# Attention, dense layer and mixture of experts in one kernel: other places for a scatter, pads and row loads, half contractions for the sixth tile, column-tiled last logits

## The edit

GpSimd scatters block 4 after six of the eight parts of the first expert's weights (before: after all eight), and block 5 after three parts of the next expert's first four (before: after four); the semaphore that tells of them is raised after the fourth in both. The three pads on ScalarE's queue move from ahead of `store_y(0)` to behind `xg_high(3)`. SyncE loads only the row number of tile 3 ahead of its turn, and that of each next tile behind the turn of the one before. Tile 5 goes through `expert_up_woven` (both output halves over the first half of the contraction, then both over the second), not through the loop's `expert_up`. The logits of blocks 4 and 5 are taken by `x1_logT` and `x1_pick`, as those of blocks 0 to 3 are, and `x1_logits` is gone; for block 5 the intermediate lies in `relu`. SyncE waits for the logits of block 4 ahead of two weight loads.

```diff
--- before.py
+++ after.py
@@ -126,7 +126,6 @@
         isfirst = const("isfirst")
         bias = const("bias")
         noise_sb = const("noise").rearrange("p (t e) -> p t e", e=E)
-        wg = const("wg").rearrange("p (n e) -> p n e", e=2 * E)
         pick = const("pick")
 
         def wg_tile(n):
@@ -360,6 +359,10 @@
 
             return (par + 1 + s) % RING
 
+        def logT_of(i, par):
+
+            return logT[ring_of(par, 1)] if i < NB else relu
+
         def ring_uses(w3, base, s):
 
             return w3 + (base + s) // RING + 1
@@ -456,6 +459,7 @@
 
             load_expert(0, range(2))
             turn_rows(NB - 2)
+            sp.wait_ge(logits_ready, TB * (NB - 1))
             load_expert(0, range(2, 4))
             sp.wait_ge(scattered, SCATTERS * KNOWN)
             sp.wait_ge(x1_turned, 16 * TB * (NB - 1))
@@ -498,7 +502,7 @@
             for p in range(PADS):
                 pad(p)
             sp.wait_ge(row_ready, 1)
-            rows = [row_of(g) for g in range(EARLY, 2 * EARLY)]
+            rows = [row_of(EARLY)]
             for n in range(2):
                 sp.wait_ge(scattered_late[n], SCATTERS)
             sp.wait_ge(spare_stored, 16)
@@ -506,6 +510,8 @@
                 for p in range((0, 2, 3)[g - EARLY], g - EARLY + 2):
                     sp.wait_ge(padded[p], 16)
                 turn_x(g, rows[g - EARLY])
+                if g + 1 < 2 * EARLY:
+                    rows.append(row_of(g + 1))
             for s in range(2):
                 turn_half(EARLY, s, first=True)
             for p in range(EARLY + 1, E):
@@ -598,7 +604,8 @@
                         pool.wait_ge(ex_taken, SUB // NARROW * (8 * (p - 1) + c + 1))
                         load_expert(p + 1, c // 2)
                 pool.wait_ge(ex_taken, SUB // NARROW * (8 * (p - 1) + parts[-1] + 1))
-                pool.sem_inc(ex_up_ready if parts[-1] < 4 else ex_down_ready, 1)
+                if parts[-1] % 4 == 3:
+                    pool.sem_inc(ex_up_ready if parts[-1] < 4 else ex_down_ready, 1)
 
             def split_first(c):
                 if c % 2 == 0:
@@ -612,13 +619,15 @@
                     last.then_inc(first_taken, 1)
 
             for c in range(8):
+                if c == 6:
+                    scatter(NB - 2, 0)
                 split_first(c)
             pool.wait_ge(first_taken, 8 * SUB // NARROW)
             pool.sem_inc(ex_up_ready, 1)
             pool.sem_inc(ex_down_ready, 1)
-            scatter(NB - 2, 0)
-            split_expert(1, range(4))
+            split_expert(1, range(3))
             scatter(NB - 1, 1)
+            split_expert(1, range(3, 4))
             pool.wait_ge(places_ready, 1)
             pool.wait_ge(scattered_late[1], SCATTERS)
             split_expert(1, range(4, 8))
@@ -697,8 +706,11 @@
             def take_logT(i, par):
 
                 act.wait_ge(logT_in_psum, i)
-                act.wait_ge(probs_turned, 16 * TB * i)
-                nc.scalar.copy(logT[ring_of(par, 1)][:], ps[:, ATT + 1, 0:TOK]).then_inc(logT_ready, 1)
+                if i < NB:
+                    act.wait_ge(probs_turned, 16 * TB * i)
+                else:
+                    act.wait_ge(g_done, NF * NB)
+                nc.scalar.copy(logT_of(i, par)[:], ps[:, ATT + 1, 0:TOK]).then_inc(logT_ready, 1)
 
             def softplus(b):
                 act.wait_ge(gate_step, GATE_STEPS * b + 3)
@@ -779,7 +791,7 @@
                     if gate:
                         if f == 0:
                             take_x1T(i)
-                        if f == 1 and attend:
+                        if f == 1:
                             take_logT(i, par)
                         if f == SOFTPLUS_AT[not attend]:
                             softplus(i - 1)
@@ -809,6 +821,7 @@
             act.wait_ge(const_loaded, 16)
             each_block(act, layer_block)
             take_x1T(NB)
+            take_logT(NB, 0)
             hidden_half(0)
             xg_high_half(1, 0)
             hidden_half(1)
@@ -818,12 +831,8 @@
             hidden(1)
             xg_high(2)
             weight_ratio(NB - 1)
+            experts = [act.value_load(order_tab[0:1, p:p + 1], min_val=0, max_val=E - 1) for p in range(PADS, E)]
             hidden_high(1)
-            experts = [act.value_load(order_tab[0:1, p:p + 1], min_val=0, max_val=E - 1) for p in range(PADS, E)]
-            act.wait_ge(pads_ready, 1)
-            for p in range(PADS, E):
-                row = act.value_load(pad_row[0:1, bass.ds(experts[p - PADS], 1)], min_val=0, max_val=(E - 1) * CAP + N)
-                act.dma_start(xs[bass.ds(row, P), :], zero_tile[:].bitcast(U16)).then_inc(padded[p], 16)
             store_y(0)
             hidden(2)
             act.wait_ge(ys_cleared, 16 * (T - TB))
@@ -831,6 +840,10 @@
             hidden_high_half(1)
             store_y(1)
             xg_high(3)
+            act.wait_ge(pads_ready, 1)
+            for p in range(PADS, E):
+                row = act.value_load(pad_row[0:1, bass.ds(experts[p - PADS], 1)], min_val=0, max_val=(E - 1) * CAP + N)
+                act.dma_start(xs[bass.ds(row, P), :], zero_tile[:].bitcast(U16)).then_inc(padded[p], 16)
 
             def halve(g, first=False):
 
@@ -1530,14 +1543,6 @@
                         last.then_inc(acc_ready, 1)
                 last.then_inc(g2_done, 1)
 
-            def x1_logits(b, t, bank):
-                pe.wait_ge(x1a_ready, 2 * b + 2)
-                pe.wait_ge(x1d_ready, b + 1)
-                for n in range(KD):
-                    last = nc.tensor.matmul(ps[:, bank, GATE_COL + t * 2 * E:GATE_COL + (t + 1) * 2 * E], x1T[:, n, t * P:(t + 1) * P], wg[:, n, :],
-                                            start=(n == 0), stop=(n == KD - 1))
-                last.then_inc(logits_ready, 1)
-
             def x1_logT(b):
 
                 pe.wait_ge(x1a_ready, 2 * b + 2)
@@ -1550,7 +1555,7 @@
                 pe.wait_ge(logT_ready, b + 1)
                 for t in range(TB):
                     last = nc.tensor.matmul(ps[:, bank, GATE_COL + t * 2 * E:GATE_COL + (t + 1) * 2 * E],
-                                            logT[ring_of(par, 1)][:, t * P:(t + 1) * P], pick, start=True, stop=True)
+                                            logT_of(b + 1, par)[:, t * P:(t + 1) * P], pick, start=True, stop=True)
                 last.then_inc(logits_ready, TB)
 
             def ranks(b, bank):
@@ -1664,22 +1669,14 @@
                     if gate and f == 1:
                         if i > 1:
                             pe.wait_ge(slots_ready, i - 1)
-                        if attend:
-                            x1_logT(i - 1)
-                        else:
-                            x1_logits(i - 1, 0, ATT)
+                        x1_logT(i - 1)
                     if gate and f == 2:
-                        if attend:
-                            x1_pick(i - 1, par, ATT)
-                        else:
-                            x1_logits(i - 1, 2, ATT)
+                        x1_pick(i - 1, par, ATT)
                     if f > 0:
                         down(i, f - 1, first)
                     elif not first:
                         down(i - 1, NF - 1, False)
                     if gate:
-                        if f == 1 and not attend:
-                            x1_logits(i - 1, 1, ATT)
                         if f == RANKS_AT[not attend]:
                             if attend:
                                 pe.wait_ge(xl_ready, TB * i + 2 * TB)
@@ -1706,9 +1703,9 @@
             down(NB - 1, NF - 1, False)
             pe.wait_ge(g_done, NF * NB)
             up_half(0, 1, 0, range(0, 2)).then_inc(up_pair, 1)
-            for t in range(TB):
-                x1_logits(NB - 1, t, ATT)
+            x1_logT(NB - 1)
             up_half(0, 1, 0, range(2, 4)).then_inc(eh_ready, 1)
+            x1_pick(NB - 1, 0, ATT)
             pe.wait_ge(h_half, 1)
             pe.wait_ge(xgh_half, 1)
             pe.wait_ge(xgl_half, 1)
@@ -1727,7 +1724,9 @@
             pe.wait_ge(tab_ready, 1)
             expert_up_woven(EARLY)
             expert_up_woven(EARLY + 1, turned=True)
-            with pe.Fori(EARLY + 2, GL - 2) as g:
+            expert_up_woven(EARLY + 2, turned=True)
+            expert_down(EARLY)
+            with pe.Fori(EARLY + 3, GL - 2) as g:
                 expert_up(g, turned=True, tell=True)
                 expert_down(g - 2)
             expert_up(GL - 2, turned=True, tell=True)
```

## The computation

```python
x = attention(q, k, v)                     # chunks of 64, softmax; (2304, 512)
h = x @ w_in                               # (512, 2048)
x = (h * clip(h + 3, 0, 6) / 6) @ w_out    # (2304, 512)
noisy = x @ w_gate + log1p(exp(x @ w_noise)) * noise
top2 = the two largest of the 8 noisy logits; weights = softmax of those two
for e in range(8):                         # experts, w1 (512, 1024), w2 (1024, 512)
    out[tokens of e] += weight * (relu(x[tokens of e] @ w1[e]) @ w2[e])
```

## The kernel as it stood

| | |
|---|---|
| time, median of 3 runs | 971.36 us (970.45 to 971.9) |
| the profiled execution's own time | 972.26 us |
| its span | 970.5 us |
| busy: TensorE / VectorE / ScalarE / GpSimd | 97% / 55% / 34% / 52% |
| share of the chain that ended last: TensorE / GpSimd / VectorE | 88% / 4% / 3% |
| granted TensorE clock, mean | 0.991 |

### Its profile

How to read it: one execution, slowest core, us unless ns; L and a number is a source line. 1 busy time by engine, 2 the same in 40 slices (tenths; PEclk the granted TensorE clock), 3 DMA queues, 4 the chain that set the end, 5 groups by cost and what they waited for, 6 DMA issues and landing times.

```text
span 970.5 us, 18409 instructions
## 1 busy us (share of the span) xinstructions
PE 942.9 (97%) x5794; PEld 831.8 (86%) x5795; DVE 535.7 (55%) x949; ACT 331.8 (34%) x470; POOL 499.9 (52%) x715
## 2 busy tenths in 40 slices
PE   6999999999999999999999999999999999999994
PEld 5999999999999999999876888888888888888883
DVE  5555556555556556573666765555555455454446
ACT  3532333243342342332323433333333333333332
POOL 6992000100200200498628988888898888703363
PEclk9999999999999999999999999999999999999997
DMA  8622232442352243664467668676677765347968
GB/s 333 250 93 76 67 119 85 100 142 77 100 151 78 88 131 99 182 198 154 130 207 162 173 173 178 177 170 168 172 180 173 188 169 112 86 97 148 199 195 304
DMA packets 200232, 147.58 MB, mean 152 GB/s; under 512 B 166256, under 2 KB 166256, under 8 KB 200176
## 3 DMA queue, kind: packets, MB, share of 16 engines
q1 hardware_dynamic: 181264, 90.73, 37.1%
q0 software_dynamic: 12288, 44.05, 14.5%
q10 hardware_dynamic: 6624, 12.06, 3.5%
HBM read 65.81 MB, written 40.63 MB: 110 GB/s over the span
## 4 chain that ended last, share of the span: by engine, by line
PE 88%; POOL 4%; DVE 3%; DMA 1%; issue 1%; ACT 1%; ACTq 1%; DVEq 0%; SPq 0%; POOLq 0%
PE ps L1496 24%; PE ps L1654 24%; PE ps L1509 18%; PE ps L1523 12%; PE ps L1527 6%; POOL W L611 3%; POOL W L608 1%; PE ps L1465 1%; PE ps L1444 1%; DVE y_lo L1431 1%; DMA EXraw<-in_w 1%; POOL routed_x L558 0%; DMA routed_x<-x_halves,slot_blk 0%; PE ps L1473 0%; DMA QKV<-qkv 0%
## 5 line engine op out<-in xcount | busy, mean ns | idle before, releaser
L1496 PE MATMUL ps<-W,xg_part 128*128 (+1 forms) x1032 | 251.4, 399 | 3.2 <-DVE xg_part L1110 2.3
L1654 PE MATMUL ps<-W,hT_part 128*128 (+1 forms) x1008 | 241.4, 395 | 0.4 <-DVE hT_part L1123 0.4
L1496 PEld LDWEIGHTS ps<-W,xg_part 128*128 128x128 f32 x1032 | 195.6, 190 | 51.4 <-issue 4.8
L1654 PEld LDWEIGHTS ps<-W,hT_part 128*128 128x128 f32 x1008 | 189.5, 188 | 44.7 <-issue 0.8
L1509 PE MATMUL ps<-x_part,W 128*128 128x384 f32 x1152 | 221.0, 340 | 0.5 <-DVE x_part L977 0.5
L1509 PEld LDWEIGHTS ps<-x_part,W 128*128 128x128 f32 x1152 | 200.8, 188 | 2.7 <-issue 0.7
L595 POOL TENSOR_TENSOR W<-EXraw,W 128x256 fp32r<-128x256 f32 x224 | 186.9, 865 | 4.7
L558 POOL DMA_INDIRECT routed_x<-x_halves,slot_blk x30 | 29.7, 989 | 296.4 <-DVE slot_blk L1060 287.8
L1523 PE MATMUL ps<-g_part,W 128*128 128x384 f32 x768 | 150.5, 338 | 0.0
L1523 PEld LDWEIGHTS ps<-g_part,W 128*128 128x128 f32 x768 | 134.5, 188 | 2.8 <-issue 2.5
L591 POOL TENSOR_SCALAR W<-EXraw 128x256 fp32r<-128x256 f32 x224 | 113.9, 534 | 22.1 <-DVE place_v L1272 16.9
(11 more groups left out here) (198 smaller groups left out, 733.8 us busy)
## 6 DMA issues: line engine op xcount, KB each, us to landing
EXraw<-in_w POOLq DMA_DIRECT2D x24, 1024.0 KB, 6.1
QKV<-qkv SPq DMA_DIRECT2D x15, 768.0 KB, 4.3
routed_y<-y_sb ACTq DMA_DIRECT2D x43, 256.0 KB, 2.5
routed_y<-zero_tile SPq DMA_DIRECT2D x14, 768.0 KB, 3.8
Wraw<-w_moe SPq DMA_DIRECT2D x16, 512.0 KB, 10.5
EXraw<-in_w SPq DMA_DIRECT2D x8, 1024.0 KB, 5.8
out<-y_lo SPq DMA_DIRECT2D x18, 256.0 KB, 4.5
routed_x<-zero_tile SPq DMA_DIRECT2D x1, 1792.0 KB, 7.0
```

The costliest lines, as they stand in the source:

```text
L1496: last = nc.tensor.matmul(dst, a(ha), b(hb), start=(opens and i == 0), stop=(closes and i == n - 1))
L1654: last = nc.tensor.matmul(ps[:, y_bank(g), :], rows[hh][:, n, :], W[hw][:, weights(slot, W1W + n * DM, DM)], start=(n == 0 and k == 0), st ...
```

## On the chip

The kernel now needs 0.73% less time.

The changed kernel takes 963.84 us (median of 4 runs, 963.11 to 965.61), the kernel before 971.63 us beside it (4 runs): ratio 0.9927, 95% interval 0.9912 to 0.9941, 7.8 us less. The two profiled executions stand further apart, 961.5 against 970.5 us of span, since the one of before was among its slower runs and the one of after was the fastest.

What follows compares the result with a forecast made beforehand. The prediction took TensorE, busy for 97% of the span, to bound the kernel. Waits of 4.5 us and logits of 2.4 us summed to 6.9 us saved, giving 964.6 us, range 962.3 to 967.5.

Steps and rivals of the forecast that it cites:

- Three waits of 1.0, 1.2 and 2.3 us go: TensorE's waits between the layers, for tile 0's low part, tile 2's relu and tile 5's split, go: together 4.5 us.
- The logits cost 1.2 us less, twice: Blocks 4 and 5: column-tiled logits cost 0.85 plus 0.74 us, not 2.83 us as 24 matmuls; 2.4 us less together.
- Tile 3 could give it back: Tile 3's low part, started at 503.22 us, taken up at 504.25 us: its chain must move up as much as TensorE.
- Up to 2 us given back: Allowance of up to 2 us for what stays at tile 3, about as much the other way for smaller waits gone.
- The way to slower that the prediction named: Displaced split, pads and weight loads make TensorE wait longer at tiles 4 to 6: about 974 us in all.

## Review

### Why the prediction was right, and what it had not seen

Predicted were 964.6 us (962.3 to 967.5) and 6.9 us less than before (971.36 less 6.9 is 964.5, so the figure was rounded up by 0.1); measured were 963.84 us and 7.8 us less. The main cause is that the change takes three waits of TensorE and its surplus matmuls for the logits out of the seam between the dense layer and the experts, and that two stretches at half clock went with them: 5.0 us of waits, 2.3 us of logits and 3.1 to 3.4 us of clock, less 1.65 us of new waits, between the two profiled executions. Nothing is won elsewhere: of the 9.0 us between the profiled spans, 8.8 us are there by tile 3's `expert_down`, and the loop behind it takes 425.2 and 425.6 us from there to its last matmuls. The largest single part is tile 5 by half contractions: done alone in the kernel before, it gave 0.31% (interval 0.19 to 0.42%), 3.0 us; taken out of the changed kernel, it cost 0.21%, with intervals that overlap, and 3.7 us in the trace.

Point by point:

- *Three waits of 1.0, 1.2 and 2.3 us go.* They went, and two of 0.4 and 0.2 us with them. The one of 1.0 us, ahead of tile 0, was sized from one execution as if it were fixed: with the scatter put back alone the wait was 0.7 us, all that follows came 1.3 us later in the trace, and the ratio to the kernel before was 0.9921 against 0.9927, no loss that four executions would show; and one execution with the old order had no such wait at all. The wait depends on when the scatter lands (tile 0 was taken up 0.7 us sooner there) and on how long VectorE takes for the low part (0.69 us there, 1.21 us in the kernel before).
- *The logits cost 1.2 us less, twice.* 2.4 to 1.4 us in the last block and 2.7 to 1.4 us behind it, 2.3 us in all. But the second came with a new wait of 0.7 us right behind it, for the first half of tile 1's split. TensorE gets there sooner, and VectorE took 1.35 us for its instruction; in one execution of the same code (with only tile 5 back in its old form) it took 0.45 us, and there was no wait. What lengthens it is open. The old form put back alone shifted TensorE by 0.9 us and the median by nothing that can be measured.
- *Tile 3 could give it back and does not.* Right: its row numbers (`slot_blk`) were written at 478.74 instead of 483.78 us, 5.0 us sooner, its transposing transfer was issued 5.6 us sooner, and TensorE took it up at 497.95 instead of 504.25 us with no wait. The slack stayed as small as it was: its low part was complete at 497.60 us, 0.35 us ahead.
- *Up to 2 us given back.* 1.65 us, but at tiles 1 and 4 and not at tile 3. At tile 4 three pads of 256 KB now leave ScalarE's queue while the tile's transposing transfer is under way; merge to merge it took 5.3 us, and 3.6 us with the pads put back. A load of 1 MB of weights overlaps it too in the changed kernel and not in the other, and no run parts the two. Moving the pads still gains: put back, they cost 2.9 us in the trace and 0.19% (1.8 us) of the median, with intervals that overlap.
- *What the sum left out: TensorE's clock.* In the kernel before, the granted clock stood at 1.00 up to the 2.3 us wait at tile 5 and fell to 0.50, which is 1.2 of 2.4 GHz, about a microsecond after TensorE's return, for about 3.4 us. With tile 5 alone back in the loop's form the wait came back at 2.24 us and the fall with it (7.39 us for 24 matmuls); with tile 5 alone changed in the kernel before, both were gone from the profiled execution. Waits of 0.7 to 1.9 us in the seam had no fall right behind them in any profiled execution. The mean granted clock is 0.991 to 0.993 in most runs of the kernel before and 0.993 to 0.996 in those of the changed one; the 9 to 11 us behind the last matmuls, at 0.50, are in it, so that 0.994 and more are what profiled executions without a fall show. What the traces show of waits and logits alone, less the new waits, makes 5.7 us; the median gained 7.8 us, so, as an estimate, about 2 us are left for the clock, and in the two profiled executions it was 3.1 to 3.4 us. So 6.9 us came out close because two misses, 1.65 us given back and the clock, point opposite ways. The Trainium skill, "TensorE: Matmul & The Clock Gate", section "Part 1: The HAM clock gate", has the clock at one of two levels, set by how busy the engine has lately been, and calls its timing variable between runs. The 0.50 and 1.00 here agree, and that tile 5's change gained less by the median (3.0 us) than by the trace (3.7 us) fits it.
- *The second fall, at 468 us of the kernel before,* came with no wait just ahead of it, behind 2.7 us of matmuls of 16 columns and 9 us after a wait of 1.0 us. The thin matmuls put back alone, the wait put back alone, and both together brought it back in none of three profiled executions; the mean granted clock of all 13 executions of those three kernels is 0.994 or 0.995, the level of traces without a fall. With both put back the kernel lost 0.32% (3.1 us) all the same. What sets the fall off stays open.

The way to slower that the prediction named, that the displaced work would make TensorE wait longer at tiles 4 to 6, showed as one wait of 1.0 us at tile 4; tiles 5 and 6 had none.

### What to carry to other kernels

In a kernel whose busiest engine is at 97%, list that engine's waits in order of time and ask of each what released it; their sum, less the waits that come up behind them, is the forecast of waits, and each part tried alone may measure less than its row says. A wait of TensorE can cost more than its length (here 2.3 us cost 3.7 us): look at the granted clock in the microseconds after it. A wait of about 1 us seen in one execution may be absent from the next, so look at a second one before it is counted. A tile whose operands are the last to arrive can be started by half of its contraction if both outputs have room in the accumulators.

### What the runs showed of the hardware

- A wait of 2.2 to 2.3 us was followed by a granted clock of 0.50 in both profiled executions that had it, and 24 matmuls of 512 columns then took 7.4 us, not about 5.8 us. Waits of 0.7 to 1.9 us in the seam had none right behind them.
- At the start of the span the granted clock reads 1.00 while TensorE waits 4.6 to 4.9 us for its first loads, but the matmuls say otherwise: in the kernel before, 32 of 64 columns take 1.13 us at 12.60 us and 0.69 us at 16.03 us, and 4 of 128 columns take 1.09 us at 10.73 us and 0.60 us at 14.70 us. There the length of like matmuls is the better witness.
- The same VectorE instruction (128x256, fp32) took 0.45 us in one execution and 1.31 to 1.37 us in three others, at the same place in the code.
- The column-tiled matmuls overlap: eight of 498 ns each (384 columns, 32 weight columns) take 0.85 us together. The Trainium skill, "TensorE: Matmul & The Clock Gate", section "Measured speedup vs the span model", has three such tiles 2.38 times as fast as one by one; the overlap agrees in kind.
- From issue to landing, a transposing transfer of a 128-row tile took 3.4 us, and 5.1 us with the tail of a 1 MB load and three 256 KB stores from other queues beside it.
